# A linear-attention state update made head by head in two column halves

### Which function is being tuned?

```python
batch, n_heads, seq, head_dim = (4, 8, 768, 48)
for t in range(S):                                  # attention with a decaying state
    kt, vt, rt = (k[:, :, t], v[:, :, t], r[:, :, t])
    cur = np.einsum('bhd,bhe->bhde', u[None] * kt, vt)
    y[:, :, t] = np.einsum('bhd,bhde->bhe', rt, state + cur)
    state = w[None, :, :, None] * state + np.einsum('bhd,bhe->bhde', kt, vt)
...
h = x @ w_in                                        # 3072 x 384 @ 384 x 2048
g = np.where(pos, h, np.where(neg, 0.0, (h + beta) ** 2 / (4.0 * beta)))
x = g @ w_out                                       # 2048 -> 384
...
expert_idx = np.argmax(logits, axis=1)              # 8 experts, 384 -> 1024 -> 384
out[mask] = gate_w[mask, None] * (h @ w2[e])
```

### What does the change do?

The product of a pair becomes two products, one for each head: 64 key columns and 48 value columns, the even head into partitions 0 to 63 of the bank and the odd one into 64 to 127. The blocks that mix heads are no longer written; the state tile is set to zero once, on POOL, and `next_state` and `sum_state` work on each head's own blocks, so each is two instructions over 64 partitions and 192 columns in place of one over 128 partitions and 384 columns.

```diff
--- before.py
+++ after.py
@@ -242,6 +242,10 @@
         def state_bank(it):
 
             return h_ps[1] if it == 0 else first[it].banks[0] if it < B else l_ps
+
+        def own_block(t, odd):
+
+            return t[DP * odd:DP * odd + DP].rearrange("p (q e) -> p q e", q=NPAIR)[:, :, D * odd:D * odd + D]
 
         def logits_through(eng, it, slot):
 
@@ -363,6 +367,7 @@
                 pool.wait_ge(filled, 13)
                 pool.affine_select(out=mask[:, :, :], in_=mask[:, :, :], compare_op=ALU.is_gt, fill=0.0,
                                    base=0, pattern=[[0, NPAIR], [1, P]], channel_multiplier=-1).then_inc(filled, 1)
+                pool.memset(state[:, :, :], 0.0).then_inc(filled, 1)
 
                 def step_table():
 
@@ -630,19 +635,26 @@
                 def next_state(it):
 
                     n, b, a = it // B, it % B, tile_set(it)
-                    step = w_step[:, :, :].rearrange("p q e -> p (q e)")
                     if n == 0:
                         dve.wait_ge(stepped, 1)
+                        dve.wait_ge(filled, 15)
                         wait(dve, "u_done", it)
-                        raises(dve.tensor_tensor(state[:, b], state_bank(it)[:, 0:HD], step, ALU.mult), "stated")
-                        return
-                    wait(dve, "summed", it - B)
-                    wait(dve, "y_done", it)
-                    raises(dve.tensor_tensor(state[:, b], sum_t[:, :], step, ALU.mult), "stated")
+                        src = state_bank(it)[:, 0:HD]
+                    else:
+                        wait(dve, "summed", it - B)
+                        wait(dve, "y_done", it)
+                        src = sum_t[:, :]
+                    for odd in range(2):
+                        last = dve.tensor_tensor(own_block(state[:, b], odd), own_block(src, odd),
+                                                 w_step[DP * odd:DP * odd + DP, :, D * odd:D * odd + D], ALU.mult)
+                    raises(last, "stated")
 
                 def sum_state(it):
                     wait(dve, "u_done", it)
-                    raises(dve.tensor_tensor(sum_t[:, :], state_bank(it)[:, 0:HD], state[:, it % B], ALU.add), "summed")
+                    for odd in range(2):
+                        last = dve.tensor_tensor(own_block(sum_t[:, :], odd), own_block(state_bank(it)[:, 0:HD], odd),
+                                                 own_block(state[:, it % B], odd), ALU.add)
+                    raises(last, "summed")
 
                 def rows_low(it):
                     c, b, a = it // B, it % B, tile_set(it)
@@ -821,10 +833,9 @@
                         logits_through(pe, it, 2)
                         if it == 2 * B:
                             pe.wait_ge(e_step, 2 + NORM_STEPS + 6)
-                    for pr in range(NPAIR):
-                        cols = slice(pr * 2 * D, (pr + 1) * 2 * D)
-                        last = pe.matmul(state_bank(it)[:, cols], flat(a.ks[:, 2 * pr:2 * pr + 2]), flat(v)[:, cols],
-                                         start=True, stop=True)
+                    for h in range(H):
+                        last = pe.matmul(own_block(state_bank(it)[:, 0:HD], h % 2)[:, h // 2], a.ks[:, h], v[:, h],
+                                         start=True, stop=True, skip_group_check=True)
                     raises(last, "u_done")
 
                 def make_y(it):
```

### What did one profiled run look like?

How to read it: one execution, slowest core, us unless ns; L and a number is a source line. 1 busy time by engine, 2 the same in 40 slices (tenths; PEclk the granted TensorE clock), 3 DMA queues, 4 the chain that set the end, 5 groups by cost and what they waited for, 6 DMA issues and landing times. The chain is left out here.

```text
span 763.1 us, 12817 instructions
## 1 busy us (share of the span) xinstructions
PE 723.9 (95%) x4947; PEld 608.4 (80%) x4948; DVE 408.3 (53%) x687; ACT 309.0 (40%) x537; POOL 122.0 (16%) x150
## 2 busy tenths in 40 slices
PE   6999999999999999999999999997199999999995
PEld 5778888888888888878888888885089989998995
DVE  6987876756566566756565555452643222223221
ACT  4467664534454445434454446444241212112120
POOL 7410012222221022222222100000610000000000
PEclk9999999999999999999999999999589999999998
DMA  8885022101121112011010001001620120202011
GB/s 159 207 207 104 12 53 73 23 10 32 32 73 32 33 32 72 10 24 32 12 42 2 1 1 42 1 1 44 209 82 29 55 84 0 83 1 82 21 61 41
DMA packets 88316, 40.36 MB, mean 53 GB/s; under 512 B 77112, under 2 KB 84928, under 8 KB 88256
## 3 DMA queue, kind: packets, MB, share of 16 engines
q1 hardware_dynamic: 86400, 34.61, 18.0%
q10 hardware_dynamic: 1856, 4.93, 1.8%
HBM read 30.10 MB, written 9.44 MB: 52 GB/s over the span
## 5 line engine op out<-in xcount | busy, mean ns | idle before, releaser
L943 PE MATMUL x_ps<-g_p,wout_hi 128*128 128x512 f32 x576 | 182.4, 398 | 0.2 <-DVE g_p L721 0.2
L961 PE MATMUL h_ps<-x0T,win_hi 128*128 128x512 f32 x576 | 178.2, 391 | 1.0 <-DVE x0T L651 1.0
L506 ACT ACTIVATE above<-h_ps,minus_one 128x512 f32<-128x512 f32 x96 | 65.9, 687 | 170.4 <-DVE mid L734 169.3
L961 PEld LDWEIGHTS h_ps<-x0T,win_hi 128*128 128x128 f32 x576 | 107.5, 188 | 23.7 <-DVE x0T L651 1.2
L943 PEld LDWEIGHTS x_ps<-g_p,wout_hi 128*128 128x128 f32 x576 | 104.6, 188 | 22.2 <-issue 1.4
L1501 PE MATMUL ch_ps<-x_p,w_p 128*128 128x512 f32 x432 | 109.4, 401 | 11.9 <-DVE w_p L1567 11.9
L734 DVE TENSOR_SCALAR mid<-h_ps 128x512 f32<-128x512 f32 x96 | 66.2, 690 | 97.7 <-PE h_ps L961 97.2
L943 PE MATMUL x_ps<-g_p,wout_lo 128*128 128x512 f32 x288 | 112.6, 391 | 0.0
L961 PE MATMUL h_ps<-x0T,win_lo 128*128 128x512 f32 x288 | 112.1, 389 | 0.0
L746 DVE TENSOR_TENSOR mid<-mid,above 128x512 f32<-128x512 f32 x96 | 70.8, 737 | 70.3 <-ACT mid L507 70.3
L1490 PE MATMUL cy_ps<-w_p,h_p 128*128 128x384 f32 x576 | 107.7, 336 | 0.0
(11 more groups left out here) (214 smaller groups left out, 622.5 us busy)
## 6 DMA issues: line engine op xcount, KB each, us to landing
xr<-xT_scratch SPq DMA_DIRECT2D x8, 768.0 KB, 4.8
rkv<-in_v SPq DMA_DIRECT2D x24, 192.0 KB, 3.0
xT_scratch<-xbuf ACTq DMA_DIRECT2D x6, 768.0 KB, 3.4
out<-acc SPq DMA_DIRECT2D x12, 384.0 KB, 2.4
rkv<-in_r SPq DMA_DIRECT2D x20, 192.0 KB, 3.6
rkv<-in_k SPq DMA_DIRECT2D x20, 192.0 KB, 3.6
win_raw<-in_moe_w_in SPq DMA_DIRECT2D x48, 64.0 KB, 3.6
wout_raw<-in_moe_w_out SPq DMA_DIRECT2D x4, 768.0 KB, 7.6
```

The costliest lines, as they stand in the source:

```text
L506: raises(act.activation(above[:, f % 2], h_ps[f % 2][:, :], ACT.Relu, bias=minus_one[:, :]), "over")
L943: last = pe.matmul(x_ps[kk][:, :], (wout_hi, wout_lo)[a][:, f, cols], g_p[:, at % NG, b], start=(f == 0 and n == 0), stop=(f == NF1 - 1 an ...
L961: last = pe.matmul(h_ps[f % 2][:, :], (win_hi, win_lo)[a][:, f // QF, kk, cols], x0T[:, c % 2, b, kk], start=(kk == 0 and n == 0), stop=(k ...
```

### What were the times without the change?

| what | value |
|---|---|
| time, median of 3 runs | 763.57 us (762.97 to 764.27) |
| span of the profiled execution | 763.1 us |
| the profiled execution's own time | not listed apart from the three runs |
| PE busy | 723.9 us (95%) |
| PEld (weight loads) busy | 608.4 us (80%) |
| DVE busy | 408.3 us (53%) |
| ACT busy | 309.0 us (40%) |
| POOL busy | 122.0 us (16%) |
| from 50 to 450 us: PE busy, DVE busy | 400.0 us, 256.2 us |
| POOL idle before its first product (L263, at 8.88 us) | 3.94 us |

### What was expected?

TensorE was taken to set the time where the change acts. 763.6 + 1.0 (update) + 0.2 (VectorE) gave 764.8 us, put at 764.5 us as part of the switching cost may already be paid; range 762.2 to 768.0 us.

### What happened to the run time?

Change in run time: +1.3%.

| | before | changed |
|---|---|---|
| median | 763.86 us (762.97 to 764.27, 4 executions) | 773.49 us (771.62 to 775.93, 4 executions) |
| ratio | | 1.0131, 95% interval 1.0117 to 1.0145 |
| span of the profiled execution | 763.1 us | 774.2 us (its own time 775.93 us) |
| PE / PEld busy | 723.9 / 608.4 us | 719.4 / 602.5 us |
| DVE busy | 408.3 us | 426.4 us |

The account below looks back on a forecast made before the run.

Parts of the forecast that it names:

- its rivals: Whole kernel: overlapping halves give 759.4 us (faster: chance 0.15); 16 instructions at a full array's pace give 782 us (slower: 0.35).
- The step on the update: TensorE's state update per tile: 16 products of 64 weight columns at 0.057 us take 0.92 us, as before; no gain.
- leaving the halves: TensorE, update after scores that use half arrays too: switching cost of 0.05 us a tile, 1.0 us in 20 tiles.
- its rival: TensorE's update: halves overlap loads and streams, 0.70 us instead of 0.92, 4.4 us back, 759.4 us; faster had chance 0.15.
- The term for VectorE: VectorE's state operations: 36 split in two, some 2.5 us more, nearly all hidden; 0.2 us exposed before the masked scores.
- The argument that VectorE had a third of the stretch free: From 50 to 450 us: TensorE is busy without a gap, so VectorE's work counts only where TensorE waits for it.

### Why was the prediction wrong?

**The main cause.** The changed kernel measured 773.5 us against 763.9 us because, in the router after the layers that the change touches, a VectorE operation on 24 elements a partition ran into POOL's memset of the expert accumulator and took 7.79 us instead of 0.18 us. With nothing altered but a wait that holds the memset until that operation is done, the changed kernel took 765.6 us, and the kernel before with the same wait stayed at 763.6 us. So 7.9 of the 9.6 us are this collision. The prediction's sum had no such term, and none of its rivals named it: it priced the work of a tile and took every later stage as unchanged. That is the step that failed.

**Why the collision came.** It is a race. In the kernel before, VectorE's small operation started 1.44 us ahead of the memset; that lead is the margin. TensorE's code of the changed kernel is 80 matmuls longer. Behind the jump over a fallback stage that is never executed, the matmul that counts the tokens of each expert started 0.68 us after VectorE's operand `hot` was there, not 0.05 us. First the kernel before, then the changed one:

```profile
538.06 0.36 DVE L1535 TENSOR_TENSOR hot<-ranked,den 128x192 f32<-128x192 f32 x1
538.47 0.80 PE L1476 MATMUL count_ps<-hot,ones 128*1 128x192 f32 x2 [7.63 <-DVE hot L1535]
```

```profile
539.48 0.36 DVE L1546 TENSOR_TENSOR hot<-ranked,den 128x192 f32<-128x192 f32 x1
540.52 0.80 PE L1487 MATMUL count_ps<-hot,ones 128*1 128x192 f32 x2 [9.04 <-DVE hot L1546]
```

VectorE's chain hangs on the count. That pushed three tiny VectorE products with two SBUF inputs under POOL's subtractions of the x tile, where they took 1.2 us each instead of 0.2 us. Timeline of the changed kernel:

```profile
542.73 3.71 POOL L1401 TENSOR_TENSOR x_p<-xr,x_p 128x512 fp32r<-128x512 f32 x3 [4.55 <-ACT x_p L1431]
542.80 1.27 DVE L1558 TENSOR_TENSOR grid<-slot,pos 1x64 f32<-1x64 f32 x1
544.10 1.19 DVE L1559 TENSOR_TENSOR grid<-grid,active 1x64 f32<-1x64 f32 x1
545.33 1.19 DVE L1560 TENSOR_TENSOR grid<-grid,number 1x64 f32<-1x64 f32 x1
```

In the kernel before these three lasted 0.21 us each, and three later operations stood under the same subtractions: a cast (0.82 us instead of 0.16 us) and two products (0.81 and 1.17 us instead of 0.20 us). The later count costs 0.63 us, the other set of operations 0.8 us more. So from the start of `hot` to the small operation VectorE's chain grew from 9.17 to 10.61 us, while POOL's stayed at 10.6 us up to the memset, and the margin was gone. Adding 80 matmuls that are never executed to the kernel before cut its margin to 0.65 us in the profiled execution and put 6 of 10 executions at 771 to 774 us. Why code further back starts the count later isn't shown. The changed kernel falls in two groups too, with medians of 764.1 and 773.3 us; 9 of 15 executions were in the upper one. That all four behind the 773.5 us were in it is partly luck, for of the eleven later ones only five were. In the two of the lower group that were profiled the count started 0.48 and 0.45 us after its operand, and the margin was 0.66 and 1.70 us; in the second POOL's subtractions also began 1.0 us later, counted from `hot`. What moves these tenths of a microsecond in a given execution stays open.

**The step on the update failed.** The prediction said that a product of 64 weight columns takes twice as long as one of 32, so that 16 of them take 0.92 us, no gain, plus 0.05 us for leaving the halves. Measured: 0.60 us in all, less even than the 0.70 us of its rival. The weight loads of the changed kernel's update and those of the output strips, in its timeline:

```profile
210.63 0.55 PEld L837 LDWEIGHTS l_ps<-rkv,ks 128*64 128x64 f32 x16
...
216.13 0.46 PEld L867 LDWEIGHTS a_ps<-sc_m,rkv 128*32 128x32 f32 x16
```

A single load of 64 columns lasts 0.138 us in this trace, so the 16 start (0.55 - 0.138) / 15 = 0.027 us apart; 16 of 32 columns end up as close, for (0.46 - 0.110) / 15 is 0.023 us. The pace of these narrow tiles went with their number and hardly with their width; the line that I drew through 32 and 128 columns doesn't pass through 64. The update's value columns were halved too, and no run tells their share from that of the weight columns. The update is worth 0.3 us a tile, 6.4 us in 20 tiles by this one. With only the split products, VectorE's operations left whole and the memset held back, the kernel took 760.8 us. "TensorEngine Tiling (Array Packing)" of the Trainium skill (Instruction Overhead) states an overhead of about 60 cycles for each matmul, so that one with free_dim 1 takes as long as one with 60. At 2.4 GHz that would be 0.025 us, an estimate from the page's figure; the 0.027 us of the trace agree, for products of 48 value columns.

**The term for VectorE was mis-sized.** The prediction had 0.08 us for each of 36 splits (2.9 us by that figure, where it wrote 2.5) and 0.2 us exposed. Measured: 0.73 instead of 0.46 us for a split sum, 0.27 us each. The exposed part is the difference between the changed kernel with the memset of the accumulator held back, 765.6 us, and the same with VectorE's operations whole, 760.8 us: 4.8 us. With that memset held in all of them, the kernel took 764.7 us with the split confined to the first eight tiles, 761.8 us with the split from the ninth on, and 760.5 us with whole operations and the state's memset: 4.2 and 1.3 us. In the early stretch VectorE has less slack than the mean: it was busy for 21.4 of the 24 us from 26 to 50 us and for 64.8 of the 85 us from 50 to 135 us before the change, and for 67.1 us of the latter after it. TensorE, without a gap there before, stood still for 2.05 us. Of this, 0.7 us comes with the faster update alone, with VectorE's operations whole. The argument that VectorE had a third of the stretch free used the mean from 50 to 450 us. From 250 to 450 us TensorE was busy for all 200 us in both kernels, and there the split cost nothing that the trace shows.

**A long wait also cost clock.** In the profiled execution of the changed kernel TensorE waited 2.79 us for the masked scores, and its timeline goes on:

```profile
42.00 1.08 PE L859 MATMUL a_ps<-rT,state 128*32 128x128 f32 x16 [2.79 <-DVE sc_m L632]
42.82 0.69 PE L862 MATMUL a_ps<-rT,state 128*32 128x128 f32 x8
43.25 1.11 PE L867 MATMUL a_ps<-sc_m,rkv 128*32 128x128 f32 x16
44.10 1.11 PE L872 MATMUL a_ps<-sc_m,vz 128*32 128x128 f32 x16
45.15 0.70 PE L809 MATMUL a_ps<-ident,rs 128*128 128x128 f32 x4
```

The strips and what stood between them took 3.15 us (42.00 to 45.15) instead of 1.67 us in the kernel before. The windows of the two kernels, 26 to 50 us (PE busy, PEld, DVE, ACT, POOL, then the granted clock as a share of 2.4 GHz, the share of DMA and GB/s), first changed, then before:

```profile
26.00:50.00 24.00, 18.98 (x196) 15.62 (x197) 21.17 (x36) 10.55 (x17) 6.08 (x7) 0.93 0.90 229
```

```profile
26.00:50.00 24.00, 21.80 (x177) 18.43 (x178) 21.37 (x34) 11.77 (x20) 8.20 (x7) 1.00 0.90 229
```

TensorE fell to its 1.2 GHz level after the idle time: the granted clock was 0.50 from 42 to 45 us, 0.86 in the next microsecond and 1.00 from 46 us on. After a wait of 2.61 us in another kernel the strips took 1.08 us again, after waits of 1.4 and 2.26 us about 0.65 us as ever. The length of the wait alone doesn't decide: in the changed kernel with the memset held back the clock was 0.50 from 28 to 30 us, behind a wait of 1.62 us. The slower strips are 1.5 us of the profiled execution, in no term of the prediction. They are a part of what the split costs in such an execution and don't come on top of it: where the changed kernel was profiled without a collision, the clock was 1.00 from 26 to 50 us, and it took 763.0 us, 2.2 us more than the 760.8 us with whole operations, not 4.8 us.

**The sum by the runs, in medians.** The faster update, with 48 unexecuted matmuls more in TensorE's code: 763.0 to 759.3 us, or -3.7 us. Without those 48: +1.5 us (the ratios to the kernel before, 0.9918 to 0.9963 and 0.9954 to 0.9981, just overlap). The split of VectorE's operations: +4.8 us. The collision, as in the first four executions: +7.9 us. Together 773.5 us, as it must be, since each step is the difference of two kernels; they were measured in several series, in which the kernel before had medians from 763.0 to 763.9 us. That the executions without the collision lie at 763 to 765 us, around the 764.5 us forecast, is chance: a gain of 4 us that I denied cancels a cost of 5 us that I overlooked.

### What carries over to other kernels?

Before the time of a change is read as its worth, look whether a long memset or copy on POOL meets a short VectorE operation anywhere in the program, also where the change doesn't reach; order the two by a semaphore, which here cost nothing beyond the noise (763.6 against 763.2 us). If executions fall in two groups, a race of this kind is a candidate, and the traces of one execution from each group show it. And take the slack of a helping engine from the stretch where it is fullest, not from the mean of the stage.

### What did the runs show of the hardware?

- 80 matmuls that are never executed moved the median from 763.0 to 771.5 us, and 48 others made a kernel 1.5 us faster. The first matmul behind the jump started 0.41 us after its operand instead of 0.05 us with the 80, and 0.05 us instead of 0.68 us with the 48.
- POOL's memset held back VectorE's operation with one SBUF input and a constant (7.79 us instead of 0.18 us), but not VectorE's subtraction with two SBUF inputs: in the kernel before the two `w_p` subtractions ran under the same memset, 1.83 us for both, as in the changed kernel, where they ran after it.
- Splitting a 128 x 384 operation into two of 64 x 192 raised its pace from 0.46 to 0.73 us; so an operation of half the partitions and half the columns took about 0.37 us.
